# A gated linear-attention and expert kernel: state updates fused, element-wise work moved from VectorE to GpSimd and ScalarE, a shorter visit plan

## The chip, the cores and the metric

The kernel runs on one NeuronCore of a Trainium2 chip. The metric is the device time of one launch in microseconds (us). All durations below are of that core.

## What is computed

The reference has three layers. In the first, for each of 4 batches and 8 heads, a complex-decayed state of 48 x 48 is carried over 768 positions:

```
mag = sqrt(a_re*a_re + a_im*a_im)
scale = minimum(mag, 0.999) / (mag + 1e-06)
for t in range(S):
    new_re = ar * S_re - ai * S_im ;  new_im = ar * S_im + ai * S_re
    S_re, S_im = new_re + k_t v_t^T, new_im
    y[t] = q_t . S_re
```

The second layer picks one of 8 experts for each of 3072 rows (argmax of x @ w_gate) and computes relu(x @ w1[e]) @ w2[e], scaled by a softmax value and a sigmoid gate. The third takes the maximum of x @ w1, x @ w2, x @ w3, clips it at zero and multiplies by w_out.

## The kernel before

The program has three blocks, `attention`, `experts` and `last_layer`, each run to its end on every engine before the next. Order within a block is written out by hand; each engine has its own instruction stream, and semaphores join them.

`attention` goes over 6 tiles of 128 positions. A tile has 8 steps, one for each group `g` of 4 of the 32 (batch, head) pairs, so there are 48 steps and a few more in which the last groups drain. In step n (tile i, group g) the engines do this, in this order:

* VectorE (`step` in the vector block): `first_state` and the rest of the state chain of group n-2, where the state moves over 4 chunks of 32 positions; `faded` and `rotated` make the keys `ke`, `kn` of group n+1; `reduced` (even g) makes `phase`; `own_mask` and `over_mask` mask the scores of group n-1; `carried_keys` makes `k3n`; `across` finishes `QT`. Besides, the decays of the next tile are made in two halves (`hf`) of four stages each: stage 0 in steps g = 1 and 5, stage 1 in 2 and 6, stage 2 in 3 and 7, stage 3 in 4 and 0 of the next tile. Four steps are called a half tile here.
* The state chain: chunks 0 and 1 are updated by `added`, four fused multiply-adds of 96x48 each (the multiplier is one value per partition and head). Chunks 2 and 3 are done by `kept` (T = M * factor, 96x192) and `joined` (M = T + new state out of PSUM, 96x192).
* The stages on VectorE: 0 `flips`; 1 `square_sum`, `denominator`, `cap`; 2 `exact_den`, `tangent`; 3 `log_ratio`, `log_decay`, `signed`. All work on 128x768 numbers, and `log_decay` writes two copies, 128x1536.
* GpSimd: `faded` and `rotated` for the queries of group n+1 (`qe`, `qn`), as soon as VectorE's `kn` of that group is there.
* ScalarE: copies TQ to `QT` and TK to `KT` out of PSUM, in odd steps xT and `decays` (`grow`, `fade`), in even steps `onward_out` (`tail`), `rounded` (`whole`), `steps_out` (`fac`), `cos_ready`, `cos_sin`; `y_rows` (`ysb`) in each; the stages: 0 `squares`, `absolute`; 1 `magnitude`; 2 `den_log`, `seed_turn`, `soft_log`; 3 `angle`.
* TensorE: the transposes TQ and TK; in even steps the product for `tail`; `key_values` (KV, which waits until VectorE's state chain of the step before has read the same PSUM bank); in even steps `factors`, in odd steps `gate_rows` and `near`; `score`; `values` (Y); in odd steps `phases`, which waits for ScalarE's xT, in even ones `logits`.

`experts` sorts the rows by expert: a chain of small VectorE instructions ranks them, TensorE's `fill` matmuls (of no use for the result) run in the gaps, 48 passes sort, and VectorE makes a plan of 31 visits (row tile, expert). GpSimd gathers the rows of each tile by indirect DMA. A visit is `up`, then `down`. `last_layer` follows.

Of the kernel before, what the change touches and what calls it, by code (L numbers as in the profile page):

```python
# [25 lines left out]
P = 128  # L26
# [4 lines left out]
GH = 4  # L31
# [70 lines left out]
def attention(nc, q, k, v, a_re, a_im, moe_w_gate, moe_w_output_gate, cst, y_dram, lg, cmat, cvec):  # L102
    ctx = ExitStack()
    with ctx:
# [6 lines left out]
        def sem(name):  # L111
# [26 lines left out]
        T = sb("T", [C2, 2, GH, D])  # L138
# [10 lines left out]
                 "den_log log_ok seed_ok logs_ok miss_den capped_ok ratio_ok angle_ok diff_ok lm_ok flip_ok turn_ok phi_sum "  # L149
                 "whole_ok phase_ok abs_ok trig_ok near_ok e_ok next_ok tail_ok f_ok fac_ok qe_ok ke_ok q_nat k_nat k3_nat "  # L150
                 "q_turned k_turned q_ev k_ev q2b_ok scored masked kv_ok m_ok t_ok s_ok y_ok y_out "
# [45 lines left out]
        def rows_before(i, g, c=0):  # L197

            return i * B + ((g - 5) // 2 + c)

# [79 lines left out]
        def _(pool):  # L280
# [26 lines left out]
            def step(i, g, static):  # L307
                if not static or i * GROUPS + g < NG - 1:
# [8 lines left out]
            def tile(i, static):  # L317
                for g in range(GROUPS):
                    step(i, g, static)

            tile(0, True)
            for i in range(1, TILES - 1):
                tile(i, True)
            tile(TILES - 1, True)

        @block.scalar
        def _(act):
# [106 lines left out]
            def step(i, g, static, more):  # L434
# [9 lines left out]
                if g % 2 == 1:  # L444
                    if n < NG:
                        nc.scalar.preload_act_table_set("natural_log_exp_and_others")
                    if n >= 5 and (n - 5) // 2 < NT:
                        wait(act, s["xt_ok"], rows_before(i, g, 1))
                        wait(act, s["lg_ok"], rows_before(i, g, -1))
                        nc.scalar.activation(xT[:, ((g - 1) // 2) % 2], PH[:, 0:DM], ACT.Copy).then_inc(s["xt_out"], 1)  # L450
                    if stage == 2:
                        den_log(*hf[:2])
                        seed_turn(*hf[:2])
                    if stage == 0:
                        if batch:
                            decays(*batch)
# [8 lines left out]
                else:  # L465
# [12 lines left out]
                    if n >= 6 and (n - 6) // 2 < NT:  # L478
                        wait(act, s["lg_ok"], rows_before(i, g - 1, 1))
                        nc.scalar.activation(lg[:, bass.ds(i * B + (g - 6) // 2, 1), :], PH[:, 0:2 * E], ACT.Copy).then_inc(s["lg_out"], 1)  # L480
# [41 lines left out]
        def _(dve):  # L522
# [49 lines left out]
            def log_decay(t, hf):  # L572
                wait(dve, s["diff_ok"], t * 2 + (hf + 1))
                wait(dve, s["f_ok"], t * B + (2 * hf + 2 - B))
                x = part(mag, hf).unsqueeze(2).broadcast_to([P, BH // 2, 2, D])
                nc.vector.tensor_scalar(part(lm, hf), x, TWO_LN_EPS, None, ALU.max).then_inc(s["lm_ok"], 1)
# [98 lines left out]
            def kept(i, g, j):  # L675

                wait(dve, s["m_ok"], G(GH * CHUNKS, i, g, (j + 1 - 2 * CHUNKS) * GH))
                wait(dve, s["s_ok"], G(GH, i, g, -2 * GH))
                nc.vector.tensor_tensor(T[:, j % 2], M[:, g % 2, j], carried(g, CHUNKS + 1 + j), ALU.mult).then_inc(s["t_ok"], 1)

            def joined(i, g, j):

                dst, done = (M[:, g % 2, j + 1], s["m_ok"]) if j + 1 < CHUNKS else (group_state(g), s["s_ok"])
                wait(dve, s["t_ok"], G(2, i, g, j - 5))
                nc.vector.tensor_tensor(dst, T[:, j % 2], new_state(g, j), ALU.add).then_inc(done, GH)  # L685

            def step(i, g, static, more):
# [18 lines left out]
                if chain:  # L706
                    added(i, g, 0)
                    added(i, g, 1)
                if live:
                    own_mask(i, g)  # L710
                if chain:
                    kept(i, g, 2)
                if live:
                    over_mask(i, g)
                if chain:
                    joined(i, g, 2)
                if stage == 0:
                    flips(*hf[:2])
                if chain:
                    kept(i, g, 3)  # L720
                if prep:
                    carried_keys(i, g)
                if chain:
                    joined(i, g, 3)
# [50 lines left out]
        def _(pe):  # L775
# [20 lines left out]
            def factors(t, b):  # L796
                wait(pe, s["tail_ok"], t * B + (b + 1))
                for j in range(H):
# [40 lines left out]
            def values(i, g):  # L839
# [3 lines left out]
                wait(pe, s["m_ok"], G(GH * CHUNKS, i, g, -2 * GH * CHUNKS))  # L843
                wait(pe, s["y_out"], G(1, i, g, -3))
                for h in range(GH):
                    for j in range(CHUNKS):
                        at = slice(j * CHUNK, (j + 1) * CHUNK)
                        nc.tensor.matmul(Y[at, h * D:(h + 1) * D], QT[:, pq, h * CHUNKS + j, 0:CHUNK], M[:, p, j, h, :],
                                         start=(h == 0), stop=False, skip_group_check=True)
                for h in range(GH):  # L850
                    for j in range(CHUNKS):
                        at = slice(j * CHUNK, (j + 1) * CHUNK)
                        ins = nc.tensor.matmul(Y[at, h * D:(h + 1) * D], SM[at, pq, h, :], vin[at, h0 + h, :],
                                               start=False, stop=(h == GH - 1), skip_group_check=True)
                ins.then_inc(s["y_ok"], 1)

            def gate_rows(i, g):

                wait(pe, s["y_out"], G(1, i, g, -3))
                wait(pe, s["lg_out"], rows_before(i, g))  # L860
                wait(pe, s["phase_ok"], batches(i, g))
                yb = ((g - 5) // 2) % 2
                for c in range(KD):
                    ins = nc.tensor.transpose(PH[:, c * P:(c + 1) * P], ysb[:, yb, c * P:(c + 1) * P], ident)
                ins.then_inc(s["xt_ok"], 1)

            def logits(i, g):
                wait(pe, s["xt_out"], rows_before(i, g - 1, 1))
                wait(pe, s["phase_ok"], batches(i, g - 1, 1))
                for c in range(KD):  # L870
                    ins = nc.tensor.matmul(PH[:, 0:2 * E], xT[:, ((g - 2) // 2) % 2, c * P:(c + 1) * P], wg[:, c, :], start=(c == 0), stop=(c == KD - 1))
# [65 lines left out]
def experts(nc, moe_w1, moe_w2, y_dram, lg, cmat, cvec, acc, token, prefetch):  # L937
    ctx = ExitStack()
    with ctx:
# [21 lines left out]
        at_tile, at_exp = sb("at_tile", [P, NT]), sb("at_exp", [P, E - 1])  # L961
        hits = sb("hits", [P, VISITS, NT])
        v_tile, v_exp = sb("v_tile", [P, VISITS]), sb("v_exp", [P, VISITS])
# [104 lines left out]
        def _(dve):  # L1068
# [46 lines left out]
            for part in range(4):  # L1115
# [4 lines left out]
                nc.vector.tensor_tensor(at_row[:, own], iota, over(slot_b[:, own], P), ALU.is_equal).then_inc(s["rows_ok"], 1)  # L1120
            dve.wait_ge(s["sorted_ok"], 1)
# [3 lines left out]
            starts = cvec[:, 32:56]  # L1125
            link(nc.vector.tensor_tensor(late[:], over(starts, E - 1), offs[:, 1:E].unsqueeze(1).broadcast_to([P, NT, E - 1]), ALU.is_ge))
            link(nc.vector.tensor_reduce(at_tile[:], late[:], axis=AX.X, op=ALU.add))
            link(nc.vector.tensor_reduce(at_exp[:], late[:].rearrange("p n e -> p e n"), axis=AX.X, op=ALU.add))
            link(nc.vector.tensor_tensor(at_tile[:], at_tile[:], cvec[:, 56:80], ALU.add))
            link(nc.vector.tensor_tensor(at_exp[:], cvec[:, 80:87], at_exp[:], ALU.subtract))  # L1130
            vs = cvec[:, 88:88 + VISITS]
            link(nc.vector.tensor_tensor(hits[:], over(vs, NT), at_tile[:].unsqueeze(1).broadcast_to([P, VISITS, NT]), ALU.is_ge))
            link(nc.vector.tensor_reduce(v_tile[:], hits[:], axis=AX.X, op=ALU.add))
# [359 lines left out]
```

## Time and profile before

| | |
|---|---|
| three timed runs, us | 1055.0, 1051.5, 1048.66 (median 1051.5) |
| the profiled execution: time, us | 1050.65 |
| its span (first to last instruction), us | 1048.9 |
| mean granted clock of TensorE, share of full speed | 0.949 |
| busy over the span: TensorE, VectorE, ScalarE, GpSimd | 94%, 60%, 51%, 18% |
| `attention` | about 0 to 402 us |
| sorting and plan | about 402 to 426 us |
| visits of `experts` | about 426 to 735 us |
| `last_layer` | about 735 to 1049 us |

The shares are averages over blocks with different limits, so each block has to be read by itself. A TensorE clock of 1.00 in a row is 2.4 GHz, and 0.50 is 1.2 GHz.

### The profile page before, as it was taken

The page shows a single profiled execution, that of the slowest core. Times are in us where ns is not written, and L with a number is a line of the kernel's source. Part 1 is how long each engine was busy: PE and PEld are TensorE (multiplying, and loading weights), DVE is VectorE, ACT ScalarE, POOL GpSimd, SP SyncE. Part 2 cuts the span into 40 slices and gives each one's busy share as a digit, 9 for nine tenths or more (in the row PEclk, how much of TensorE's full clock was granted, in tenths as well). Part 3 has the DMA queues.
Part 4 walks back from the last instruction along what each step waited for, and adds up shares of the span by engine and source line. Part 5 has one row for each costly group of instructions (what it writes and reads, how often), then busy time and mean ns, then how long its engine had stood idle before and what let it go on. Part 6 is the DMA issues. An engine that isn't in the chain of part 4 may idle for free. (4 is left out here: it accounts for less than half of the span.)

```text
span 1048.9 us, 27551 instructions
## 1 busy us (share of the span) xinstructions
PE 981.8 (94%) x10480; PEld 842.5 (80%) x10481; DVE 624.3 (60%) x1565; ACT 530.9 (51%) x887; POOL 185.6 (18%) x193
## 2 busy tenths in 40 slices
PE   5789999899989979899999999999899999999997
PEld 2466677667666767799999999999788889898986
DVE  5599999999998886456556556556622221212120
ACT  6688898888887740345545545544521212122211
POOL 2112222121211210511011000000122212222212
PEclk9689988988998898999999999999999999999999
DMA  9433454535442206622322321300000000000000
GB/s 184 95 67 80 88 107 98 104 69 123 93 87 47 60 26 241 241 100 68 135 94 72 130 87 47 121 0 1 1 16 16 16 16 23 8 23 8 31 1 31
DMA packets 172051, 74.87 MB, mean 71 GB/s; under 512 B 152864, under 2 KB 165280, under 8 KB 171936
## 3 DMA queue, kind: packets, MB, share of 16 engines
q1 hardware_dynamic: 165408, 59.15, 22.4%
q0 software_dynamic: 3072, 9.44, 2.7%
q10 hardware_dynamic: 3456, 4.72, 1.2%
q8 instruction: 75, 1.23, 0.5%
q14 instruction: 40, 0.33, 0.1%
HBM read 63.86 MB, written 9.44 MB: 70 GB/s over the span
## 5 line engine op out<-in xcount | busy, mean ns | idle before, releaser
L1233 PE MATMUL B<-xT,W 128*128 x1488 | 173.0, 277 | 2.5 <-issue 2.4
L1233 PEld LDWEIGHTS B<-xT,W 128*128 128x128 f32 x1488 | 170.7, 193 | 3.0 <-issue 3.0
L1155 DVE TENSOR_TENSOR W2l<-W,W2h 128x768 fp32r<-128x768 f32 x124 | 113.2, 955 | 37.6 <-ACT W2h L1055 36.2
L1423 PE MATMUL L<-zT,high 128*128 128x512 f32 x324 | 126.1, 389 | 2.6 <-DVE low L1379 2.6
L1423 PE MATMUL L<-zT,low 128*128 128x512 f32 x324 | 126.2, 389 | 0.0
L1423 PE MATMUL L<-zT_low,high 128*128 128x512 f32 x324 | 126.1, 389 | 0.0
L1055 ACT ACTIVATE W2h<-W 128x768 fp32r x124 | 104.3, 846 | 34.2 <-PE B L1251 31.7
L1396 DVE TENSOR_TENSOR m<-L,m 128x512 f32<-128x512 f32 x36 | 24.9, 691 | 129.9 <-PE L L1423 128.6
L1331 POOL TENSOR_TENSOR h_low<-h_full,hz 128x512 fp32r<-128x512 f32 x36 | 46.5, 1291 | 312.5 <-ACT hz L1364 312.5
L1364 ACT ACTIVATE hz<-h_full 128x512 fp32r<-128x512 f32 x36 | 22.8, 632 | 148.1 <-DVE h_full L1402 148.1
L1043 ACT ACTIVATE hid_h<-B 128x512 fp32r<-128x512 f32 x62 | 37.0, 598 | 111.6 <-PE B L1233 111.6
L1147 DVE SCALAR_TENSOR_TENSOR hid_l<-B,hid_h 128x512 fp32r<-128x512 f32 x62 | 42.8, 691 | 84.2 <-ACT hid_h L1043 84.1
L1251 PE MATMUL B<-W2h,hid_h 128*128 128x384 f32 x248 | 85.7, 346 | 0.4 <-DVE W2l L1155 0.4
L1251 PE MATMUL B<-W2l,hid_h 128*128 128x384 f32 x248 | 83.6, 337 | 0.0
L1251 PE MATMUL B<-W2h,hid_l 128*128 128x384 f32 x248 | 83.3, 336 | 0.0
L297 POOL TENSOR_TENSOR qe<-qin,grow 128x192 f32<-128x192 f32 x48 | 28.5, 594 | 281.6 <-DVE kn L606 264.7
L1423 PEld LDWEIGHTS L<-zT,high 128*128 128x128 f32 x324 | 60.8, 188 | 15.3 <-issue 2.8
L672 DVE SCALAR_TENSOR_TENSOR M<-M,fac,KV 96x48 f32<-96x48 f32 x384 | 71.0, 254 | 2.9 <-PE KV L835 2.9
L835 PEld LDWEIGHTS KV<-vblk,k3n 64*96 64x96 f32 x768 | 44.1, 188 | 35.7 <-issue 35.7
L1423 PEld LDWEIGHTS L<-zT,low 128*128 128x128 f32 x324 | 60.8, 188 | 12.6
L1423 PEld LDWEIGHTS L<-zT_low,high 128*128 128x128 f32 x324 | 60.8, 188 | 12.5
L835 PE MATMUL KV<-vblk,k3n 64*96 64x96 f32 x768 | 51.9, 283 | 15.7 <-DVE state L685 15.6
(176 smaller groups left out, 1965.4 us busy)
## 6 DMA issues: line engine op xcount, KB each, us to landing
W<-in_moe_w SPq DMA_DIRECT2D x16, 1536.0 KB, 9.3
are<-in_a_re SPq DMA_DIRECT2D x12, 384.0 KB, 4.2
aim<-in_a_im SPq DMA_DIRECT2D x12, 384.0 KB, 5.3
qin<-in_q SPq DMA_DIRECT2D x24, 192.0 KB, 3.1
kin<-in_k SPq DMA_DIRECT2D x24, 192.0 KB, 4.2
vin<-in_v SPq DMA_DIRECT2D x24, 192.0 KB, 3.3
vblk<-in_v SPq DMA_DIRECT2D x96, 48.0 KB, 2.4
attention_rows<-ysb ACTq DMA_DIRECT2D x24, 192.0 KB, 3.1
```

What stands on the lines that cost most here:

```text
L297: nc.gpsimd.tensor_tensor(qe[:, p], qin[:, h:h + GH], grow[:, h:h + GH], ALU.mult).then_inc(s["qe_ok"], 1)
L672: nc.vector.scalar_tensor_tensor(out=dst, in0=M[:, g % 2, j, h, :], scalar=fac[:, h0 + h, CHUNKS + 1 + j:CHUNKS + 2 + j], in1=new_state(g, ...
L835: ins = nc.tensor.matmul(KV[a][0:C2, h * 2 * D:(h + 1) * 2 * D], k3n[at, p, h].rearrange("p c d -> p (c d)"), vblk[at, gg * GH + h].rearra ...
L1043: nc.scalar.activation(hid_h[:, p, half * 512:(half + 1) * 512], banks[2 * p + half][:], ACT.Relu).then_inc(s["hid_high_ok"], 1)
L1055: nc.scalar.activation(W2h[:, g], w2raw[:, bass.ds(base + g * GC, GC)], ACT.Copy).then_inc(s["w2_high_ok"], 1)
L1147: nc.vector.scalar_tensor_tensor(out=hid_l[:, p, at], in0=banks[2 * p + half][:], scalar=0.0, in1=hid_h[:, p, at], op0=ALU.max, op1=ALU.su ...
L1155: nc.vector.tensor_tensor(W2l[:, g], w2raw[:, bass.ds(base + g * GC, GC)], W2h[:, g], ALU.subtract).then_inc(s["w2_low_ok"], 1)
L1233: ins = nc.tensor.matmul(banks[2 * p + half][:, j % 4 * P:(j % 4 + 1) * P], W1[:, w, c * FF + j * P:c * FF + (j + 1) * P], xf[:, bass.ds(x ...
L1251: ins = nc.tensor.matmul(banks[4 + p][:, 0:DM], h_[:, p, j * P:(j + 1) * P], w_[:, g, at:at + DM], start=(j == 0 and k == 0), stop=(j == K ...
L1331: nc.gpsimd.tensor_tensor(h_low[:, j], h_full[:, u % 2], hz[:, j], ALU.subtract).then_inc(s["h_low"], 1)
L1396: nc.vector.tensor_tensor(m2[:], banks[1 + 3 * (u % 2)][:], m1[:], ALU.max).then_inc(s["m2_ok"], 1)
L1423: ins = nc.tensor.matmul(out_, stationary(a_, c), moving(b_, c), start=(c == 0 and k == 0), stop=(c == count - 1 and k == 2))
```

## The change

* `kept` and `joined` are gone; `added` does all four chunks (16 instructions of 96x48 in place of 8 of them and 4 of 96x192). Chunk 2 now comes ahead of `own_mask` and chunk 3 ahead of `over_mask`.
* `denominator` (stage 1) and `tangent` (from stage 2 to stage 3) go to GpSimd, behind its `qe` and `qn`; so does `carried_keys` of odd groups. The first ones of tile 0 stay on VectorE.
* `log_decay` writes one copy (128x768); ScalarE writes the other (`twin`) one step later, behind `decays`, and TensorE's `factors` waits for it.
* The last row tile's `gate_rows` and `logits` use the banks TQ and TK in place of PH, and so wait for other things. In the drain steps `values` does its two sums in the other order.
* In `experts`, the tile of a visit is the visit number less its expert's number, so that four instructions of the plan go and two shrink; the plan is made ahead of the wait for the sorted rows; TensorE reads the first visit's plan ahead of its first gathered tile; two `fill` matmuls go.

```diff
-            def kept(i, g, j):
-                nc.vector.tensor_tensor(T[:, j % 2], M[:, g % 2, j], carried(g, CHUNKS + 1 + j), ALU.mult).then_inc(s["t_ok"], 1)
-            def joined(i, g, j):
-                nc.vector.tensor_tensor(dst, T[:, j % 2], new_state(g, j), ALU.add).then_inc(done, GH)
...
                     added(i, g, 0)
                     added(i, g, 1)
+                if chain:
+                    added(i, g, 2)
                 if live:
                     own_mask(i, g)
                 if chain:
-                    kept(i, g, 2)
+                    added(i, g, 3)
                 if live:
                     over_mask(i, g)
-                if chain:
-                    joined(i, g, 2)
...
-                if prep:
+                if prep and g % 2 == 0:
                     carried_keys(i, g)
...
                 if stage == 1:
-                    denominator(*hf[:2])
                     cap(*hf[:2])
                 if stage == 2:
                     exact_den(*hf[:2])
-                    tangent(*hf[:2])
```

```diff
+            def step(i, g, more):          # GpSimd
                     faded(*following)
                     rotated(*following)
+                hf = half_at(i, g, more)
+                if hf and hf[2] == 1:
+                    denominator(*hf[:2])
+                if hf and hf[2] == 3 and i + g:
+                    tangent(*hf[:2])
+                if g % 2 == 1:
+                    carried_keys(i, g)
```

```diff
+            def twin(t, hf):               # ScalarE
+                wait(act, s["lm_ok"], t * 2 + (hf + 1))
+                nc.scalar.activation(part(lm, hf)[:, :, 1, :], part(lm, hf)[:, :, 0, :], ACT.Copy).then_inc(s["twin_ok"], 1)
...
+                    if stage == 0 and batch:
+                        decays(*batch)
+                    if made and made[2] == 3:
+                        twin(*made[:2])
                     if stage == 0:
-                        if batch:
-                            decays(*batch)
                         squares(*hf[:2])
```

```diff
             def gate_rows(i, g):
                 wait(pe, s["y_out"], G(1, i, g, -3))
-                wait(pe, s["lg_out"], rows_before(i, g))
-                wait(pe, s["phase_ok"], batches(i, g))
+                if last_rows(i, g):
+                    wait(pe, s["q_ev"], NG)
+                else:
+                    wait(pe, s["lg_out"], rows_before(i, g))
+                    wait(pe, s["phase_ok"], batches(i, g))
...
-            fill(2)
+            fill(1)
...
-            fill(11)
+            fill(10)
...
             fill(7)
+            pe.wait_ge(s["planned"], 1)
+            first = planned_at(0)
             pe.wait_ge(gathered[0], 16)
             tile_in(0, 6)
-            pe.wait_ge(s["planned"], 1)
```

## Rows read from the trace of the kernel before

**Rows 1.** Busy time in stages (columns: PE, PEld, DVE, ACT, POOL, clock, DMA, GB/s)
```profile
60.00:345.00 285.00, 260.35 (x5201) 195.31 (x5203) 276.74 (x914) 237.11 (x427) 60.71 (x76) 0.89 0.43 89
426.00:735.00 309.00, 306.48 (x2308) 304.73 (x2309) 179.02 (x248) 149.90 (x210) 27.13 (x21) 0.99 0.26 90
```

**Rows 2.** VectorE in order of time: the same instruction, one half tile apart
```profile
166.86 0.35 DVE L659 TENSOR_TENSOR M<-state,fac 96x192 f32<-96x192 f32 x1
...
196.40 0.35 DVE L659 TENSOR_TENSOR M<-state,fac 96x192 f32<-96x192 f32 x1
```

**Rows 3.** Groups by line and form, 110 to 310 us (busy us, mean ns)
```profile
L672 DVE SCALAR_TENSOR_TENSOR M<-M,fac,KV 96x48 f32<-96x48 f32 x219 | 40.5, 254 | 0.0
L305 POOL TENSOR_TENSOR qn<-qe,trig 128x384 f32<-128x384 f32 x28 | 28.1, 1004 | 3.7
L679 DVE TENSOR_TENSOR T<-M,fac 96x192 f32<-96x192 f32 x55 | 21.3, 388 | 0.7
L297 POOL TENSOR_TENSOR qe<-qin,grow 128x192 f32<-128x192 f32 x27 | 16.0, 594 | 152.2 <-DVE kn L606 152.2
L614 DVE TENSOR_TENSOR k3n<-kn,tail 128x384 f32<-128x384 f32 x27 | 14.8, 548 | 0.0
L563 DVE TENSOR_TENSOR ratio<-aim,ratio 128x768 f32<-128x768 f32 x7 | 6.7, 958 | 0.2
L576 DVE TENSOR_SCALAR lm<-mag 128x1536 f32<-128x1536 f32 x6 | 5.7, 950 | 0.0
```

**Rows 4.** ScalarE in order of time: QT copies open steps; two rows between
```profile
60.70 0.57 ACT L412 ACTIVATE QT<-TQ 96x512 f32<-96x512 f32 x1
...
260.40 0.59 ACT L412 ACTIVATE QT<-TQ 96x512 f32<-96x512 f32 x1 [0.43 <-PE TQ L809]
...
268.14 0.58 ACT L412 ACTIVATE QT<-TQ 96x512 f32<-96x512 f32 x1
...
274.30 0.59 ACT L412 ACTIVATE QT<-TQ 96x512 f32<-96x512 f32 x1
...
283.13 0.58 ACT L412 ACTIVATE QT<-TQ 96x512 f32<-96x512 f32 x1
...
288.10 0.85 ACT L337 ACTIVATE turn<-are 128x768 f32<-128x768 f32 x1
288.84 0.34 ACT L428 ACTIVATE ysb<-Y 128x192 f32<-128x192 f32 x1
289.18 0.59 ACT L412 ACTIVATE QT<-TQ 96x512 f32<-96x512 f32 x1
...
322.12 0.59 ACT L412 ACTIVATE QT<-TQ 96x512 f32<-96x512 f32 x1 [3.42 <-PE TQ L809]
...
337.30 0.59 ACT L412 ACTIVATE QT<-TQ 96x512 f32<-96x512 f32 x1
...
345.46 0.58 ACT L412 ACTIVATE QT<-TQ 96x512 f32<-96x512 f32 x1
```

**Rows 5.** One step, GpSimd's long instruction and VectorE's beside it
```profile
168.94 1.01 POOL L305 TENSOR_TENSOR qn<-qe,trig 128x384 f32<-128x384 f32 x1
...
168.04 1.48 DVE L672 SCALAR_TENSOR_TENSOR M<-M,fac,KV 96x48 f32<-96x48 f32 x8
169.65 0.50 DVE L679 TENSOR_TENSOR T<-M,fac 96x192 f32<-96x192 f32 x1
```

**Rows 6.** The last steps of the attention block
```profile
392.58 1.32 PE L835 MATMUL KV<-vblk,k3n 64*96 64x96 f32 x16 [1.38 <-DVE state L685]
...
399.53 0.49 ACT L450 ACTIVATE xT<-PH 128x384 f32<-128x384 f32 x1 [0.65 <-PE PH L864]
```

**Rows 7.** Sorting and plan, and the first visit
```profile
406.51 0.87 DVE L1102 TENSOR_TENSOR_SCAN cum<-cmat,B 128x24 f32<-128x24 f32 x8 [0.33 <-PE B L1189]
419.00 0.18 DVE L1122 CAST token<-B 128x24 int32<-128x24 f32 x1 [2.16 <-PE B L1196]
426.25 7.25 PE L1233 MATMUL B<-xT,W 128*128 x48 [2.39 <-issue]
```

More of the change, by code:

```diff
@@ L199, in rows_before, with last_rows @@
             return i * B + ((g - 5) // 2 + c)
+        def last_rows(i, g):
+            return isinstance(i, int) and i * GROUPS + g == NG + 3
         def y_stores(i, g):
@@ L305, in rotated, with denominator, tangent, carried_keys @@
                 nc.gpsimd.tensor_tensor(qn[:, p], x, trig[:, h:h + GH], ALU.mult).then_inc(s["q_nat"], 1)
-            def step(i, g, static):
-                if not static or i * GROUPS + g < NG - 1:
+            def denominator(t, hf):
+                wait(pool, s["mag_ok"], t * 2 + (hf + 1))
+                wait(pool, s["abs_re_ok"], t * 2 + (hf + 1))
+                nc.gpsimd.tensor_tensor(part(ratio, hf), part(turn, hf), part(mag, hf), ALU.add).then_inc(s["den_ok"], 1)
+            def tangent(t, hf):
+                wait(pool, s["rden_ok"], t * 2 + (hf + 1))
+                nc.gpsimd.tensor_tensor(part(ratio, hf), part(aim, hf), part(ratio, hf), ALU.mult).then_inc(s["ratio_ok"], 1)
+            def carried_keys(i, g):
+                h, p = g * GH, g % 2
+                wait(pool, s["tail_ok"], i * B + (g // 2 + 1))
+                wait(pool, s["k_nat"], G(1, i, g, 1))
+                wait(pool, s["kv_ok"], G(1, i, g, -1))
+                x = tail[:, h:h + GH].unsqueeze(2).broadcast_to([P, GH, 2, D])
+                nc.gpsimd.tensor_tensor(k3n[:, p], kn[:, p], x, ALU.mult).then_inc(s["k3_nat"], 1)
+            def step(i, g, more):
+                if i * GROUPS + g < NG - 1:
                     following = (i, g + 1) if g + 1 < GROUPS else (i + 1, 0)
@@ L315, in _ @@
             rotated(0, 0)
-            def tile(i, static):
+            for i in range(TILES):
                 for g in range(GROUPS):
[L319 to L324, printed above, removed]
+                    step(i, g, i < TILES - 1)
         @block.scalar
@@ L850, in values, with before @@
[L850 to L855, printed above, removed]
+                def before(first):
+                    wait(pe, s["m_ok"], G(GH * CHUNKS, i, g, -2 * GH * CHUNKS))
+                    for h in range(GH):
+                        for j in range(CHUNKS):
+                            at = slice(j * CHUNK, (j + 1) * CHUNK)
+                            ins = nc.tensor.matmul(Y[at, h * D:(h + 1) * D], QT[:, pq, h * CHUNKS + j, 0:CHUNK], M[:, p, j, h, :],
+                                                   start=(first and h == 0), stop=(not first and h == GH - 1), skip_group_check=True)
+                    return ins
@@ new lines, in own @@
+                def own(first):
+                    for h in range(GH):
+                        for j in range(CHUNKS):
+                            at = slice(j * CHUNK, (j + 1) * CHUNK)
+                            ins = nc.tensor.matmul(Y[at, h * D:(h + 1) * D], SM[at, pq, h, :], vin[at, h0 + h, :],
+                                                   start=(first and h == 0), stop=(not first and h == GH - 1), skip_group_check=True)
+                    return ins
+                if isinstance(i, int) and i == TILES:
+                    own(True)
+                    before(False).then_inc(s["y_ok"], 1)
+                else:
+                    before(True)
+                    own(False).then_inc(s["y_ok"], 1)
```

82 lines of the change are left out of this document (37 added, 45 removed).

## The prediction, on record before the changed kernel was timed

> **What bounds the kernel now.** I read busy time by stages first. From 60 to 345 us VectorE is busy for 276.7 of 285 us [rows 1]; the order of time shows why that is a bound: the instruction that opens a step recurs after 29.54 us, with no gap on VectorE between [rows 2]. So a half tile (four steps) takes 29.54 us because VectorE has that much to do. In the visits TensorE is busy for 306.5 of 309 us [rows 1]: nothing that VectorE saves counts there, and what comes earlier at 426 us comes earlier at the end. Sorting lies between.
>
> Then the question is who is next in the attention block. ScalarE is busy for 237 of 285 us [rows 1], and that share misleads, because its waits are in part no slack: it waits for TensorE's answers to its own copies. The order of time gives it by steps, from one QT copy to the next [rows 4]: stage 0 takes 6.05 us (283.13 to 289.18, ScalarE without a gap), stage 1 takes 7.74 (260.40 to 268.14), stage 2 takes 6.16 (268.14 to 274.30), and stage 3 takes 8.83 where VectorE sets the pace (274.30 to 283.13), but only 8.16 where ScalarE was behind and caught up (337.30 to 345.46). Sum: 6.05 + 7.74 + 6.16 + 8.16 = 28.11 us. That is ScalarE's own pace with TensorE at full clock, 1.43 us below VectorE's 29.54.
>
> **VectorE, per half tile.** Consecutive instructions overlap by about 0.08 us, so 0.08 comes off each mean.
> * Denominator and tangent leave: two of 128x768 with two SBUF inputs, 0.958 each [rows 3], so 2 x 0.88 = 1.76 off.
> * Odd groups' k3n leave: 2 x (0.548 - 0.08) [rows 3] = 0.94 off.
> * The log decays are written once. The trace has only the 128x1536 form, 0.950 us [rows 3]. Half the elements cost at least half, 0.475, and at most the old price: between 0.48 and 0 off. I take 0.40, near proportion.
> * State updates: eight fused ones in place of two T of 0.388 [rows 3] and two joins like the 96x192 instruction of 0.35 [rows 2]. Old: 2 x 0.31 + 2 x 0.27 = 1.16. New: 8 x 40.5/219 = 8 x 0.185 = 1.48 less 0.08 = 1.40 [rows 3]. So 0.24 more per step, 0.96 more per half tile. Fusing by itself is a loss on this engine; what it buys is that the KV bank is read sooner.
> * Sum: -1.76 - 0.94 - 0.40 + 0.96 = -2.14: VectorE would need 27.4 us.
>
> **ScalarE, per half tile.** The twin copy is 128x768. The same shape, Abs, takes 0.74 from its start to its successor's (288.10 to 288.84) [rows 4]; its whole duration, 0.85, is the other bound. It stands in stage 0, where ScalarE has no gap, so nothing hides it: 28.11 + 0.74 = 28.85 (28.6, if stage 1 has some wait to give, to 29.0). So ScalarE, not VectorE, sets the new pace, and of VectorE's 2.1 us only 29.54 - 28.85 = 0.7 reaches the time. If ScalarE had cover, the twin would be free and the gain 1.4.
>
> **GpSimd.** 128x192 takes 0.594 and 128x384 takes 1.004 [rows 3], 2.14 ns for each element more; 128x768 is then 1.83 us by estimate (at least 1.0; 2.0 if doubled). Per half tile it does 4 x 1.6 + 2 x 1.83 + 2 x 1.0 = 12 us of 29: not a bound. In its queue denominator, tangent and k3n stand behind qe and qn, so only the next group's qe and qn stand behind them, and these wait for kn, which comes a step later. The denominator is read a step later (den_log); k3n is read by TensorE a step later; the tangent is read in its own step by the arctan. It is ready about 1.6 + 1.83 + 0.3 for the gaps = 3.7 us after kn, and the arctan is ScalarE's last work of that step, behind a table load and both sines. This is the tightest join: 0 to 0.5 us per half tile, and I take 0.
> GpSimd and VectorE get in each other's way: T beside qn took 0.50 us where its mean is 0.39, and it ended 0.2 us after qn did, while the eight fused updates beside the same qn took their usual 1.48 [rows 5]. After the change it is these updates, which read KV out of PSUM, that lie beside the long GpSimd instructions (16 x 0.18 = 2.9 us of updates, and the masks, follow kn), so I take 0.1 us per half tile; the other bound is both 1.83 us instructions in the open, 3.7. The Trainium skill ("SBUF — State Buffer", section "Who interferes with whom") says that a VectorE instruction with two SBUF inputs contends with a GpSimd one that reads SBUF, and that the second to come waits for the whole of the first. The row agrees. By that rule applied without regard to order, each denominator and tangent costs VectorE its full length.
>
> **Attention in sum.** From the QT copy at 60.70 to that at 345.46 there are 38 steps in 284.8 us [rows 4]: nine half tiles and a stage 2 and 3. New: 9 x 28.85 + 6.16 + 8.16 = 274.0. To this come waits while TensorE runs at its lower level. The stage's mean clock is 0.89 [rows 1], and one such stretch made ScalarE wait 3.42 us for TQ (322.12) [rows 4]; ten half tiles have one each, mostly partly hidden. I take 4 us in all (0 to 10), and 1 us for locks: 279. Gain 5.8 us.
> In the last tile from 345 us, ScalarE and TensorE wait for each other already; no gain. In the drain steps TensorE's KV waits for VectorE's state (1.38 us at 392.58 [rows 6]) and VectorE then for KV. There the state is ready earlier: in three steps k3n (0.47) no longer stands ahead of it, and in all of them T and its join no longer wait for each other, a few tenths. I take 1.8 us for the drain (0.5 to 2.5). The last rows' copy at 399.53 waited 0.65 for transposes held by the previous logits [rows 6]: 0.6.
>
> **Sorting and first visit.** One fill less ahead of the ranking: VectorE's wait of 0.33 goes [rows 7]. The plan moves into the 2.16 us in which VectorE waited for the sorted rows, and takes about as long; so the tokens come little sooner. TensorE then waited 2.39 us, for the plan and its register loads, before the first visit [rows 7]. With the plan read ahead, what is left is ScalarE's copy of the first tile, about half a microsecond: 1.9 (1 to 2.4). The visit after that idle stretch took 7.25 us; if it runs at a higher clock up to 1.5 more. Together 2.3 us (1 to 4.5). All of it lasts to the end, as TensorE is full from there.
>
> **The sum.** 5.8 + 1.8 + 0.6 + 2.3 = 10.5 us off the profiled execution's 1050.65: 1040.15. That execution lies 0.85 below the median of the runs shown; so 1041.0.
>
> **The rivals.**
> 1. *Forecast: ScalarE takes over the pace.* 1041, own range 1034 to 1047. Chance 0.55.
> 2. *TensorE's lower clock eats the attention gain.* ScalarE now has no slack, so each slow stretch is paid in full: 10 us instead of 4. Then attention gains nothing (-0.2), the ends 4.7: 1047. For it: 0.89 and the 3.42 us. Against: stage 0 was 6.05 long even behind such a stretch, and KV waits less. 0.2.
> 3. *ScalarE's waits shrink too and VectorE keeps the pace.* 27.4 x 9 + 14.8 = 261.4, plus 4: gain 19, with the ends 24: 1027. Against: the steps of rows 4 with no gap. 0.1.
> 4. *The port (slower).* If the denominator or tangent begins just before VectorE's k3n, cap or log ratio instead of under the updates, VectorE stands still for it. With both exposed, VectorE needs 27.4 + 3.7 = 31.1, 1.5 more than now: +15 over the block, less the ends 4.7: 1062. It decides once more than 2.1 us per half tile are blocked; up to there it is only a smaller gain. For it: the T of 0.50. Against: the order of the step. 0.1. By the skill's rule without the order the time would be this one, and the trace bears it out only for the kind of instruction, not for the place.
> The other 0.05: a late tangent or twin that holds up arctan or factors, around 1050.
>
> **How the numbers follow.** The range for 8 in 10 reaches into rivals 2 and 3, leaving rival 4 and the bottom of 3 out: 1031 to 1050. A measurement of this kernel can tell some 0.5%, 5.3 us, from no change, so faster means below 1046.2. Faster: 0.5 of rival 1, 0.08 of 2, 0.1 of 3, and 0.02: 0.70. Slower (above 1056.8): 0.1 and 0.01. Same: 0.19.
>
> **What would show it.** Right: VectorE idle for about 1.4 us per half tile, waiting for whole or the arctan; ScalarE without gap but for fac and ysb; half tiles near 29.0 us; no VectorE instruction of 1 us or more where 0.56 or 0.95 was usual; twin near 0.85; the fused updates still 1.48 per eight; the first visit less than 1 us after the first tile's transposes. Wrong: half tiles at 27.5 (ScalarE's chain mistaken), at 29.5 with more slow stretches, or VectorE's 128x384 and 128x768 instructions at 1.5 to 2.5 us (port).

## The result: 1038.2 us, and the profile after

| | before | after |
|---|---|---|
| median of the runs | 1052.99 us (4 runs, 1048.66 to 1055.0) | 1038.16 us (4 runs, 1032.75 to 1041.36) |
| profiled execution | 1050.65 us, span 1048.9 | 1041.36 us, span 1039.6 |
| mean granted clock | 0.949 | 0.957 |

The ratio of the runs is 0.9881, with a 95% interval of 0.9851 to 0.9911. A second set on another occasion gave 1040.8 us (6 runs) against 1049.33, ratio 0.9911 (0.9881 to 0.9940). So the change is worth 9 to 13 us, about one per cent. The forecast was 1041.0.

**Busy time in stages**, of the kernel after, for [rows 1]:

```profile
60.00:345.00 285.00, 258.08 (x5359) 194.76 (x5355) 261.35 (x1056) 248.81 (x447) 115.32 (x118) 0.92 0.43 90
```

VectorE fell from 276.7 to 261.4 us, ScalarE rose from 237.1 to 248.8 and GpSimd from 60.7 to 115.3. No engine is full any more, so the order of time has to say who leads.

**ScalarE in order of time**, QT copies of the kernel after, for [rows 4]; the first and the last lie 38 steps apart, as in [rows 4]:

```profile
62.83 0.57 ACT L438 ACTIVATE QT<-TQ 96x512 f32<-96x512 f32 x1
...
258.76 0.60 ACT L438 ACTIVATE QT<-TQ 96x512 f32<-96x512 f32 x1
...
266.18 0.58 ACT L438 ACTIVATE QT<-TQ 96x512 f32<-96x512 f32 x1
...
273.63 0.59 ACT L438 ACTIVATE QT<-TQ 96x512 f32<-96x512 f32 x1 [0.48 <-PE TQ L824]
...
282.11 0.58 ACT L438 ACTIVATE QT<-TQ 96x512 f32<-96x512 f32 x1
...
288.75 0.60 ACT L438 ACTIVATE QT<-TQ 96x512 f32<-96x512 f32 x1
...
310.48 0.58 ACT L438 ACTIVATE QT<-TQ 96x512 f32<-96x512 f32 x1
...
313.98 0.85 ACT L388 ACTIVATE lm<-lm 128x768 f32<-128x768 f32 x1
314.71 0.85 ACT L353 ACTIVATE seed<-are 128x768 f32<-128x768 f32 x1
...
317.12 0.60 ACT L438 ACTIVATE QT<-TQ 96x512 f32<-96x512 f32 x1
...
340.47 0.58 ACT L438 ACTIVATE QT<-TQ 96x512 f32<-96x512 f32 x1
```

A half tile at full clock is 288.75 to 317.12, 28.37 us: ScalarE is without a gap in stage 0 (310.48 to 317.12, 6.64 us, the copy in it 0.73 from its start to its successor's). The half tile ahead of it took 29.99 us (258.76 to 288.75): its stage 2 was 7.45 us where it is 6.16 in an undisturbed half tile, behind a wait for TensorE's TQ, and its stage 3 was 8.48 for 8.16. Of the ten stage 2 steps between the first and the last QT copy shown, four took 7.20 to 7.45 us.

**VectorE in order of time**, for [rows 2], in the same half tile: now it has gaps, and they are waits for ScalarE.

```profile
289.12 0.35 DVE L691 TENSOR_TENSOR M<-state,fac 96x192 f32<-96x192 f32 x1
...
290.70 0.55 DVE L621 SCALAR_TENSOR_TENSOR phase<-whole,PH 128x384 f32<-128x384 f32 x1 [0.32 <-ACT whole L395]
...
304.27 0.55 DVE L621 SCALAR_TENSOR_TENSOR phase<-whole,PH 128x384 f32<-128x384 f32 x1 [0.47 <-ACT whole L395]
...
310.61 0.96 DVE L613 SCALAR_TENSOR_TENSOR turn<-flip,ratio 128x768 f32<-128x768 f32 x1 [0.49 <-ACT ratio L384]
...
317.49 0.35 DVE L691 TENSOR_TENSOR M<-state,fac 96x192 f32<-96x192 f32 x1
```

**Its waits in sum**, from 60 to 340 us (us in all, times, longest):

```profile
DVE phase L621 <- ACT whole L395: 9.9, 18, 1.6
DVE turn L613 <- ACT ratio L384: 5.1, 9, 0.7
```

**Groups by line and form**, 110 to 310 us, for [rows 3]:

```profile
L704 DVE SCALAR_TENSOR_TENSOR M<-M,fac,KV 96x48 f32<-96x48 f32 x332 | 60.3, 254 | 1.0 <-PE KV L850 1.0
...
L325 POOL TENSOR_TENSOR k3n<-kn,tail 128x384 f32<-128x384 f32 x14 | 14.0, 1002 | 0.0
...
L317 POOL TENSOR_TENSOR ratio<-aim,ratio 128x768 f32<-128x768 f32 x7 | 12.8, 1822 | 0.0
...
L313 POOL TENSOR_TENSOR ratio<-turn,mag 128x768 f32<-128x768 f32 x7 | 12.7, 1815 | 2.1 <-ACT mag L367 2.1
...
L646 DVE TENSOR_TENSOR k3n<-kn,tail 128x384 f32<-128x384 f32 x14 | 7.7, 548 | 0.0
```

VectorE's k3n kept its 0.548 us and the fused update its 0.254 (60.3/332 = 0.182 each in sequence, 0.185 before). The updates did so beside a GpSimd instruction of 1.8 us, as here, VectorE first and then GpSimd:

```profile
304.75 2.18 DVE L704 SCALAR_TENSOR_TENSOR M<-M,fac,KV 96x48 f32<-96x48 f32 x12
```

```profile
305.56 1.82 POOL L317 TENSOR_TENSOR ratio<-aim,ratio 128x768 f32<-128x768 f32 x1
```

Twelve updates take the same 2.18 us where no long GpSimd instruction lies beside them (experiment 9). The k3n wasn't put to that test: from 60 to 345 us no VectorE k3n overlaps a GpSimd instruction. Nothing on VectorE was stretched.

**TensorE where its level changes**, in the kernel after, behind a wait of 0.81 us for ScalarE's `tail`:

```profile
172.17 1.53 PE L814 MATMUL LX<-mats,lm 128*96 128x9 f32 x16 [0.81 <-ACT tail L426]
...
175.15 1.46 PE L903 MATMUL PH<-wg,xT 128*128 128x16 f32 x6
176.46 1.07 PE L824 MATMUL TQ<-mats,qn 128*96 128x128 f32 x4
```

and the same wait four half tiles later, with the upper level behind it:

```profile
290.26 1.53 PE L814 MATMUL LX<-mats,lm 128*96 128x9 f32 x16 [0.81 <-ACT tail L426]
...
293.69 0.62 PE L824 MATMUL TQ<-mats,qn 128*96 128x128 f32 x4
```

TQ is 0.62 at the upper level (2.4 GHz) and 1.07 in the first rows, at the lower (1.2 GHz; the granted clock from 175.2 to 178.3 us is 0.50). ScalarE waits for these products. In the stage 2 steps of 7.23 and 7.45 us the clock was 0.78 and 0.73, in two of 6.16 us 1.00. Seven of the nine stage 1 steps have the wait of 0.80 or 0.81 us. Four of the seven are followed by a long stage 2 step, three are not, so the wait by itself doesn't settle whether the level falls. (One of the four, of 7.20 us, also holds 1.25 us in which TensorE stood for no reason that the profile names.)

**The ends**, for [rows 6, 7], and the start of the last layer, all of the kernel after:

```profile
384.87 0.92 PE L850 MATMUL KV<-vblk,k3n 64*96 64x96 f32 x16 [1.08 <-DVE state L704]
...
392.20 0.49 ACT L476 ACTIVATE xT<-TQ 128x384 f32<-128x384 f32 x1 [0.54 <-PE TQ L893]
...
398.91 0.87 DVE L1134 TENSOR_TENSOR_SCAN cum<-cmat,B 128x24 f32<-128x24 f32 x8
...
417.16 5.62 PE L1266 MATMUL B<-xT,W 128*128 x48 [0.99 <-ACT xT L1067]
...
727.39 0.62 PE L1456 MATMUL L<-zT,high 128*128 128x512 f32 x1 [2.55 <-DVE low L1412]
```

The path from the scan to the first visit fell from 19.74 us [rows 7] to 18.25, and the visit from 7.25 to 5.62. The visits then take as long as before, and the last layer took 316.3 us (723.33 to the end) where it took 314.6: its first products ran at the lower level in this execution (0.62, 0.63 and 0.63; 0.47, 0.39 and 0.39 before).

The profiled difference adds up: start +2.1 (62.83 against 60.70), attention -7.1 (277.64 against 284.76), last tile and drain -2.3, sorting -1.8, visits -1.9 (1.6 of it the first), last layer +1.7: together -9.3, the spans' 1048.9 - 1039.6.

### The profile page after: what moved, and what is told of

Same layout as the page of the kernel before. It is cut to its first block and busy times, and to the rows that moved or that the text cites. A ratio compares the mean times of both kernels' runs of the same rounds, so it can differ in the third digit from the quotient of the medians.

```text
span 1039.6 us, 27669 instructions
## 1 busy us (share of the span) xinstructions
PE 972.4 (94%) x10476; PEld 836.8 (80%) x10477; DVE 597.7 (57%) x1709; ACT 537.3 (52%) x898; POOL 245.6 (24%) x237
## 5 line engine op out<-in xcount | busy, mean ns | idle before, releaser
L704 DVE SCALAR_TENSOR_TENSOR M<-M,fac,KV 96x48 f32<-96x48 f32 x576 | 104.7, 254 | 2.7 <-PE KV L850 2.6
L1054 POOL DMA_INDIRECT xs<-attention_rows,token x24 | 25.3, 1054 | 182.7 <-PE B L1252 147.0
L850 PEld LDWEIGHTS KV<-vblk,k3n 64*96 64x96 f32 x768 | 41.8, 181 | 22.2 <-issue 22.2
```

Source lines behind the costliest of these rows:

```text
L704: nc.vector.scalar_tensor_tensor(out=dst, in0=M[:, g % 2, j, h, :], scalar=fac[:, h0 + h, CHUNKS + 1 + j:CHUNKS + 2 + j], in1=new_state(g, ...
L850: ins = nc.tensor.matmul(KV[a][0:C2, h * 2 * D:(h + 1) * 2 * D], k3n[at, p, h].rearrange("p c d -> p (c d)"), vblk[at, gg * GH + h].rearra ...
L1054: pool.indirect_dma_start(out=xs[:, n % NX, :], out_offset=None, in_=y_dram, in_offset=bass.IndirectOffsetOnAxis(ap=token[:, n:n + 1], axi ...
```

## Experiments

The ratio is always that of the runs to runs of the kernel before on the same chip, with its 95% interval. "Half tile" is four steps between ScalarE's QT copies.

**1. The change, once more.** The edit: none.

> The changed kernel as it is, to have it on this chip beside the next ones. Both theories: about 1038 us, ratio to the kernel before 0.988 (0.985 to 0.991).

1040.8 us, 0.9911 (0.9881 to 0.9940). Of its ten stage 2 steps five took 6.91 to 7.46 us, the others 5.77 to 6.16. A longer stretch at 280 to 297 us, behind 1.87 us in which TensorE stood for no named reason, cost 3.3 us more (stages 0 and 1 of 8.02 and 9.38 us for 6.64 and 7.42). The 38 steps took 280.8 us (277.6 in the first profile), and the clock from 60 to 340 us was 0.88 (0.92). So how often and how long the level is the lower one differs from one execution to the next, and is worth 3 us in the same program.

**2. VectorE writes both copies of the log decays, ScalarE none.**

```diff
-                    if made and made[2] == 3:
-                        twin(*made[:2])
-                if isinstance(t, int) and t == 0 and hf == 0:
+                if True:
                     x = part(mag, hf).unsqueeze(2).broadcast_to([P, BH // 2, 2, D])
...
                 wait(pe, s["tail_ok"], t * B + (b + 1))
-                wait(pe, s["twin_ok"], t * 2 + b // 2)
```

> The changed kernel with the twin undone alone: VectorE writes both copies of the log decays (0.95 us in place of 0.55), ScalarE does no copy. Theory, ScalarE's chain sets the pace: ScalarE loses 0.74 us per half tile and VectorE, at about 27.6 us of work, stays under ScalarE's 28.1; 4 to 7 us faster than the changed kernel. Rival, VectorE sets the pace: 0.4 us more per half tile, 4 us slower. Rival, TensorE's lower clock sets it: within 2 us.

1023.88 us, 0.9747 (0.9716 to 0.9779): 17 us less than the changed kernel of experiment 1 (by the two intervals 13 to 22), far more than any theory had. QT copies of this kernel, one half tile:

```profile
200.46 0.58 ACT L438 ACTIVATE QT<-TQ 96x512 f32<-96x512 f32 x1
...
206.62 0.59 ACT L438 ACTIVATE QT<-TQ 96x512 f32<-96x512 f32 x1
...
214.83 0.58 ACT L438 ACTIVATE QT<-TQ 96x512 f32<-96x512 f32 x1
...
220.75 0.60 ACT L438 ACTIVATE QT<-TQ 96x512 f32<-96x512 f32 x1
...
228.17 0.58 ACT L438 ACTIVATE QT<-TQ 96x512 f32<-96x512 f32 x1
```

Stage 0 is 5.92 us and the half tile 27.71. The 38 steps take 266.5 us, 14.2 less than in experiment 1 and 11.1 less than in the first profile. Nine copies fall into them, 9 x 0.73 = 6.6 us. The rest, 7.6 and 4.5 us, is time lost at the lower level: no stage 2 step here is longer than 6.16 us, and the clock is 0.94 from 60 to 340 us. The level falls here too (TQ 1.07 us at 198.26), but it is back at the upper one within 1 us of the start of the next stage 2 step, and that step takes 6.16 us at a clock of 0.95. TensorE's waits show what became shorter: the tail decays kept it waiting 6.9 us in the changed kernel, 2.6 here, and none of the 0.8 us waits of stage 1 is left.

```profile
PE LX L811 <- ACT tail L426: 2.6, 8, 0.4
```

**3. and 4. One more ScalarE copy in stage 0, of the same 128x768, in the changed kernel and in the kernel before.** The edit is the same in both:

```diff
                         absolute(*hf[:2])
+                        wait(act, s["junk_ok"], hf[0] * 2 + hf[1] - 2)
+                        nc.scalar.activation(junk[:], part(are, hf[1]), ACT.Copy).then_inc(s["junk_ok"], 1)
```

> The changed kernel with one more ScalarE copy of 128x768 in each stage 0 (10 in all, into a tile that nothing reads). Theory, ScalarE's chain sets the pace: 10 x 0.74 = 7.4 us slower than the changed kernel (6 to 9). Rival, VectorE sets the pace and ScalarE has slack: 0 to 2 us.

> The kernel before with the same 10 extra ScalarE copies. Theory, VectorE set the pace there with 29.54 us against ScalarE's 28.1: the copy is covered, 0 to 2 us slower than before. Rival, ScalarE set the pace already: 7.4 us slower.

In the changed kernel: 1050.91 us, 1.0019 (0.9998 to 1.0041), 10 us slower than without it (11 by the ratios, with an uncertainty of 4), where 6 to 9 was expected. In the kernel before: 1048.46 us, 0.9998 (0.9977 to 1.0018), nothing. The same work is hidden while VectorE sets the pace and paid in full, and by the medians more than in full, once ScalarE does. In the profile of the changed kernel with the copy TensorE's wait in stage 1 grew from 0.81 us to 1.54 or 1.55:

```profile
232.79 1.53 PE L817 MATMUL LX<-mats,lm 128*96 128x9 f32 x16 [1.54 <-ACT tail L427]
```

Seven of its nine stage 1 steps took 8.15 to 8.36 us where 7.42 is usual, the clock from 60 to 340 us was 0.85, and the 38 steps took 287.2 us.

**5. The sorting, the plan and the first visit alone, on the kernel before.** The edit takes the whole experts part of the change and nothing of the attention part.

> The kernel before with only the sorting and visit part of the change (shorter and earlier plan, plan read ahead, two fill matmuls fewer). From the profiles of before and after: 1.8 us less up to the first visit and 1.6 us less in it, 3.4 us faster than before (2 to 4.5); the prediction's term was 2.3. Rival: the visits are bound by gathers or weights and nothing is left at the end, 0.

1049.69 us, 0.9993 (0.9974 to 1.0012): nothing to be measured, a miss. Its profile has the shorter stage (22.3 us from the first reduction to the first visit, 24.0 before, and a visit of 5.62), but this execution's attention ended 4.9 us later, behind one long stretch at the lower level (clock 0.50 from 366.02 to 377.61):

```profile
366.02 0.59 ACT L412 ACTIVATE QT<-TQ 96x512 f32<-96x512 f32 x1 [2.47 <-PE TQ L809]
...
377.61 0.58 ACT L412 ACTIVATE QT<-TQ 96x512 f32<-96x512 f32 x1
```

**6. Chunks 2 and 3 unfused again, in the changed kernel.**

```diff
-                if chain:
-                    added(i, g, 2)
                 if live:
                     own_mask(i, g)
                 if chain:
-                    added(i, g, 3)
+                    kept(i, g, 2)
                 if live:
                     over_mask(i, g)
+                if chain:
+                    joined(i, g, 2)
+                    kept(i, g, 3)
+                    joined(i, g, 3)
```

> The changed kernel with chunks 2 and 3 of the state chain done again by T = M * factor and a join. By counted work VectorE has 0.96 us less per half tile. Theory, the port: T has two SBUF inputs and now lies beside GpSimd's denominator, tangent and k3n, so some T take 1 to 2 us instead of 0.35, and the kernel is 5 to 20 us slower than the changed one. Rival, no exclusion but for the order of the queue: T stays under 0.5, and as ScalarE sets the pace the time is within 2 us of the changed kernel.

1060.37 us, 1.0095 (1.0076 to 1.0115): 19 to 23 us slower than the changed kernel, by its two ratios. Here is the lock that the fourth rival spoke of, in the groups of this kernel from 110 to 310 us:

```profile
L712 DVE TENSOR_TENSOR T<-M,fac 96x192 f32<-96x192 f32 x51 | 39.8, 779 | 0.9
```

and in its order of time, GpSimd first and then VectorE:

```profile
211.33 1.80 POOL L314 TENSOR_TENSOR ratio<-turn,mag 128x768 f32<-128x768 f32 x1
```

```profile
211.55 1.80 DVE L712 TENSOR_TENSOR T<-M,fac 96x192 f32<-96x192 f32 x1
213.84 0.35 DVE L712 TENSOR_TENSOR T<-M,fac 96x192 f32<-96x192 f32 x1
```

The same instruction takes 0.35 us free and 1.80 beside GpSimd's, which began 0.22 us ahead of it, and ends 0.2 us after it. Its mean is 779 ns, twice the 388 of [rows 3]: 8 x 0.39 = 3.1 us per half tile, which by estimate brings VectorE from 27.1 less the 0.5 of experiment 9 to about 29.7, above ScalarE's 28.4. The new order of these instructions costs little by itself: VectorE's idle time ahead of T is 0.9 us in these 200 us, and ahead of the joins 2.6. The 38 steps take 298.8 us, some 16 more than 9.5 times 29.7; what makes up the rest isn't told apart.

**7. Denominator and tangent back on VectorE, the copy kept.**

```diff
-                if hf and hf[2] == 1:
-                    denominator(*hf[:2])
-                if hf and hf[2] == 3 and i + g:
-                    tangent(*hf[:2])
```

(and the two calls in VectorE's step, as in the kernel before)

> The changed kernel with denominator and tangent back on VectorE, twin kept. VectorE's work goes from 27.3 to 29.0 us per half tile against ScalarE's 28.9: the two are level. Theory, ScalarE's chain sets the pace: 0 to 4 us slower than the changed kernel. Rival, VectorE sets it: 1.76 x 9.5 = 17 us slower.

1037.61 us, 0.9878 (0.9856 to 0.9899): as the changed kernel. The 1.76 us per half tile that GpSimd took from VectorE bring nothing while ScalarE leads. VectorE then has no gap left (its opening instruction comes at 178.34 and again at 207.00 us, 28.66 later) and is level with ScalarE.

**8. All tail keys back on VectorE, the copy kept.**

```diff
-                if g % 2 == 1:
-                    carried_keys(i, g)
...
-                if prep and g % 2 == 0:
+                if prep:
                     carried_keys(i, g)
```

> The changed kernel with all tail keys back on VectorE, twin kept. VectorE's work goes to 28.2 us per half tile, under ScalarE's 28.9. Theory, ScalarE's chain sets the pace: 0 to 2 us slower than the changed kernel. Rival, VectorE sets it: 0.94 x 9.5 = 9 us slower.

1039.48 us, 0.9917 (0.9889 to 0.9945): as the changed kernel too.

**9. The four fused updates alone, on the kernel before.**

```diff
+                if chain:
+                    added(i, g, 2)
                 if live:
                     own_mask(i, g)
                 if chain:
-                    kept(i, g, 2)
+                    added(i, g, 3)
                 if live:
                     over_mask(i, g)
-                if chain:
-                    joined(i, g, 2)
...
-                if chain:
-                    kept(i, g, 3)
                 if prep:
                     carried_keys(i, g)
-                if chain:
-                    joined(i, g, 3)
```

> The kernel before with all four state updates fused, in the changed kernel's order, and nothing else of the change. The prediction's term: the fused pairs cost VectorE 0.96 us more per half tile than the T and join pairs with their mean wait, and VectorE keeps the pace of the kernel before, so 9.5 half tiles x 0.96 = 9 us slower in the attention part, less the 1.8 us that the drain gains: about +7 us against before (5 to 9). Rival (the port keeps the unfused updates slow anyway: the unfused T stretched when other GpSimd work lay beside it, and the fused one never does): the exchange is even or a gain, within 2 us of before or faster.

1054.42 us, 1.0049 (1.0030 to 1.0069): 5 us slower than before. VectorE's opening instruction, one half tile apart in this kernel:

```profile
136.35 0.35 DVE L659 TENSOR_TENSOR M<-state,fac 96x192 f32<-96x192 f32 x1
...
166.35 0.35 DVE L659 TENSOR_TENSOR M<-state,fac 96x192 f32<-96x192 f32 x1
```

30.00 us with no gap on VectorE between, 0.46 more than [rows 2], so about 9.5 x 0.46 = 4.4 us. The 38 steps take 291.8 us, 7.0 more than before, but two of its half tiles took 34.4 us, where the kernel before has one of 33.5 and the others take about 30. Some 4 of the 7.0 may be this one stretch more, so the price in time is taken from the runs.

**10. GpSimd makes the copy, behind its tail keys, in place of ScalarE.**

```diff
+            def twin(t, hf):
+                wait(pool, s["lm_ok"], t * 2 + (hf + 1))
+                nc.gpsimd.tensor_copy(part(lm, hf)[:, :, 1, :], part(lm, hf)[:, :, 0, :]).then_inc(s["twin_ok"], 1)
```

> The changed kernel with the copy of the log decays made by GpSimd, behind its tail keys in the stage 0 steps, in place of ScalarE. Theory (ScalarE's chain sets the pace of the changed kernel and GpSimd has room): ScalarE's half tile falls to about 27.7 us, the time to that of the kernel in which VectorE writes both copies, about 1024 us (1020 to 1030), with VectorE 0.4 us per half tile lighter than there. Rival (GpSimd's copy of 384 numbers per partition takes 1 us or more on the port that it shares with VectorE, or arrives late for TensorE's factors): half tiles of 28.5 us and more, 1032 to 1040 us.

1033.57 us, 0.9854 (0.9828 to 0.9880): 6 us less than the changed kernel of experiment 1 by the ratios (with an uncertainty of 4), and not the 17 of experiment 2. GpSimd's copy takes 0.83 us and stage 0 is back at 5.92 us, as expected; but two stretches of its profile break the pace. The first:

```profile
200.79 0.58 ACT L441 ACTIVATE QT<-TQ 96x512 f32<-96x512 f32 x1
...
210.35 0.59 ACT L441 ACTIVATE QT<-TQ 96x512 f32<-96x512 f32 x1 [3.29 <-PE TQ L825]
...
220.22 0.58 ACT L441 ACTIVATE QT<-TQ 96x512 f32<-96x512 f32 x1
```

and TensorE in it:

```profile
206.05 1.35 PE L797 MATMUL PH<-turn,mats 128*128 128x384 f32 x2 [2.61 <-issue]
...
209.23 1.09 PE L825 MATMUL TQ<-mats,qn 128*96 128x128 f32 x4
```

TensorE stood for 2.61 us ahead of the phase products, for a reason that the profile doesn't name, and then ran at the lower level. The two steps from 200.79 took 19.43 us where 14.31 is usual (6.16 + 8.15). With the second stretch (26.05 us for 19.51) this costs 11.7 us; without them the 38 steps would take 265.6 us, near the 266.5 of experiment 2. Such a stand of TensorE, without a reason in the profile, precedes a long stretch in experiments 1 (1.87 us), 5 (1.53), 6 (2.02) and here (2.61, and 1.60 in the second); its cause stays open.

**11. The attention part alone: sorting, plan and first visit as before.**

> The changed kernel with the sorting, the plan and the first visit as before: the attention part of the change alone. Theory (the stage itself is shorter by the 3.3 us that the profiles show): 3 us slower than the changed kernel. Rival (what the sorting part saves is lost to a first visit or a wait on a transfer that comes when it comes): as the changed kernel, within 1 us, or a ratio to before of 0.99.

1043.14 us, 0.9945 (0.9921 to 0.9969). The changed kernel's ratios are 0.9911 and 0.9881, so the sorting part is worth 3.6 or 6.7 us there, each with an uncertainty of 4; the first isn't clear of noise. In the profile the 38 steps take 277.5 us, as in the changed kernel, and the first visit is the old one:

```profile
420.56 7.25 PE L1265 MATMUL B<-xT,W 128*128 x48 [2.33 <-issue]
```

24.3 us from the first reduction to this, and 7.25 for it; with the new part 22.3 and 5.62.

**12. TensorE's wait for the tail decays filled**: the key and value products are made twice in the ten steps that have the products behind this wait.

```diff
-                for h in range(GH):
+                for h in [*range(GH)] * (2 if g in (1, 5) and i < TILES - 1 else 1):
                     for a in range(2):
```

> The changed kernel, where TensorE does its key and value products twice in the ten steps in which it otherwise waits 0.8 us for the tail decays: 0.9 us more work in each, which fills that wait. Theory (the lower granted clock that follows this wait makes the long stage 2 steps): stage 2 steps of 6.2 us instead of 7.2 to 7.5, and 4 to 8 us faster in spite of the added work. Rival (the clock falls for other reasons, or the added work is on the path): no gain, or up to 9 us slower.

1037.18 us, 0.9887 (0.9865 to 0.9910); the profiled execution 1029.13 us. In its profile none of the ten stage 2 steps is longer than 6.16 us, and no wait of 0.8 us is left. TensorE ahead of one of them:

```profile
169.04 1.53 PE L814 MATMUL LX<-mats,lm 128*96 128x9 f32 x16
...
171.79 0.84 PE L903 MATMUL PH<-wg,xT 128*128 128x16 f32 x6
172.48 0.62 PE L824 MATMUL TQ<-mats,qn 128*96 128x128 f32 x4
```

PH takes 0.84 us where it took 1.46, TQ 0.62 where it took 1.07. The level still falls elsewhere (TQ 1.07 us at 115.85 and at 243.62; the clock is 0.93 from 60 to 340 us), but not through a stage 2 step. The 38 steps take 273.0 us, against 277.6 and 280.8 without the filling, although TensorE has more to do: 32 products take 1.60 us where 16 took 0.92, 10 x 0.68 = 6.8 us in all. In the medians there is less of it: the ratio lies between the changed kernel's two, and the other six runs, 1035.9 to 1038.1, were not profiled. The kernels that keep the wait have 2 to 5 long stage 2 steps of ten in their profiles (four and five in the changed kernel, three in experiment 7, two in 8, five in 11), this one and experiment 2 have none. (Experiment 10, which hasn't the wait either, has two, in the stretches told there.) So the long steps go with the wait, in one profiled execution of each kernel; that filling it gains in the median is not shown.

## Why the prediction came out as it did

**Who sets the pace.** Right. VectorE was to need 27.4 us per half tile and ScalarE 28.85. In the undisturbed half tile VectorE needs 28.37 less its gaps of 0.32, 0.47 and 0.49, 27.1; ScalarE needs all of 28.37, its waits for TensorE's answers counted in, as the prediction counted them. It is 0.5 less than forecast because stage 1 fell from 7.74 to 7.42 and stage 0 grew by 0.59 where 0.74 was put (the parenthesis of the prediction, that stage 1 has some wait to give, was the better value). Experiments 3, 4, 7, 8 and 9 show it from both sides: ScalarE work is free before and dear after, and VectorE work is dear before (experiment 9) and free after.

**The lower clock.** 4 us was put for it, 0 to 10. Nine half tiles at 28.37 with a stage 2 and 3 of 14.3 make 269.6 us; measured were 277.6 and 280.8, so it took 8 to 11, at and beyond the top of its range. Of all terms this one was the furthest too small. The misses, 0.5 x 9 and the 1 us for locks less, 4 to 7 more for the clock, nearly cancel: 277.6 and 280.8 against the forecast 279. That is luck: at the forecast pace of 28.85 the same loss would have left 0 to 3 us of the attention gain. Nor has each half tile such a stretch in the changed kernel: from 288.75 to 317.12 us the clock is 1.00. This term is rival 2's mechanism at part strength: it ate some of the gain and not all of it, since the pace had gained more than was thought.

**The copy's price** was mis-sized with it, as the clock's loss was put down as a sum of its own and not as part of the price. The copy was priced at 0.74 us per half tile, 7 us in all. Taking it away gained 17 (experiment 2), and adding one cost 10 (experiment 3). The direct part is right: 0.73 us in its stage 0 step. The rest, as far as the profiles show it, comes because everything of ScalarE's that TensorE waits for moves back with it and TensorE stands still longer ahead of the factors: not at all in stage 1 without the copy, 0.81 us with one, 1.54 with two. With the wait TensorE is more often and longer at its lower level (clock 0.94, 0.92 and 0.88, 0.85), and ScalarE waits for its products in turn. The order of these is argued from single profiles; experiment 12, which takes away the wait alone, bears it out in its profile and not in its median.

**The fused updates.** Forecast +0.96 us per half tile; measured +0.46 in the profile (experiment 9), and +5.1 us in the runs. Right in sign and twice too large in size: fusing alone is a loss. But it was costed alone, and that hid what it is for. Beside GpSimd's long instructions the unfused T costs 1.80 us, so with them in place fusing gains about 20 us (experiment 6). The prediction had the row for it, T at 0.50 beside a 1.01 us qn [rows 5], and used it for the fourth rival only.

**The port.** 0.1 us per half tile was put, and nothing is to be seen of it: the updates, which have one input in PSUM, keep 0.18 each. Experiment 6 shows that the rival's mechanism is real, and that the change steers past it. The Trainium skill ("SBUF — State Buffer", section "Who interferes with whom") says that VectorE instructions with two SBUF inputs are locked out for the whole of a GpSimd instruction that reads SBUF and began first; the T of 1.80 us beside 1.80 agrees.

**What GpSimd takes.** 1.83 us was estimated for 128x768; it is 1.82. The tangent was in time: the arctan has no gap ahead of it (309.74 in the half tile shown, 0.57 after the second sine's start at 309.17).

**Drain and last rows.** 2.4 forecast, 2.3 in the profile.

**Sorting and first visit.** 2.3 forecast; 3.4 to 3.6 in the profiles, 3.6 or 6.7 with an uncertainty of 4 in the runs on top of the attention part (experiment 11), and nothing to be measured on the kernel before (experiment 5). The visit's 1.6 us at the higher clock was named as a possible addition and should have been in the sum. Why experiment 5 shows nothing of it is open: its long stretch in attention is in the profile of one execution, and whether the part brings such stretches or they came by chance isn't told apart.

**Not foreseen.** The start: the QT copy of step 3 comes 2.1 us later in the profile of after (in experiment 1 not at all, 60.30). The last layer: its first products ran at the lower level (+1.7); the kernels of experiments 1, 2, 9 and 11 have that too (315.9 to 316.2 us), those of 10 and 12 not (314.5), so it goes with the execution and not with the change.

In sum the forecast of 10.5 us off 1050.65 is made of an attention term of 5.8 (measured 7.1, or 5.0 with the start), a drain of 2.4 (2.3), an experts part of 2.3 (3.4, and 0.3 in the other visits), and nothing for the last layer, which took 1.7 more. The sum came out because misses of both signs met.

**The better kernel** is that of experiment 2: 1023.88 us, 2.5% under before and 1.6% under the changed kernel. VectorE pays 0.4 us per half tile for both copies, which its gaps of 1.28 us cover.

## What to carry to other kernels

When work is moved off the engine that leads, price each piece on the engine that leads afterwards: here 0.4 us on VectorE's slack would have been free, and 0.73 us on ScalarE cost 17 us of 1050, more than twice its own length. Price an edit together with its neighbours, as the fusing that loses 5 us alone gains 20 beside GpSimd's work. And a short wait of TensorE is not worth its length alone: look at what the products behind it take, and who waits for them.

## What the hardware did that was not expected

* A wait of 0.8 us on TensorE was followed by a stage 2 step at the lower level in some half tiles (TQ 1.07 us for 0.62) and not in others (0.62), and in none with 0.7 us of repeated products in its place, in the profiled execution: 273.0 us for 38 steps with the added work, 277.6 and 280.8 without it.
* A 96x192 VectorE instruction with two SBUF inputs took 0.35 us free and 1.80 behind a 1.80 us GpSimd one; VectorE's k3n, which also has two SBUF inputs, and the fused updates were not stretched in the changed kernel: the first lay clear of every GpSimd instruction, and the second, whose other input is in PSUM, took 2.18 us for twelve with a long one beside them and without.
* The same copy of 128x768 takes 0.83 us on GpSimd and 0.85 on ScalarE (0.73 in sequence), while an add or a product of two tensors of that shape takes 1.82 us on GpSimd and 0.96 on VectorE.
